# Later stores of expert outputs, earlier weights of the second expert, and bounds read inside a product

### What does this kernel compute?

```python
x = attention(q, k, v)                       # 2304 tokens x 512
do_compute = x @ w_skip > 0                  # which tokens are routed at all
logits = x[do_compute] @ w_gate              # 8 experts, the largest wins
for e in range(8):                           # w1: 512 x 1024, w2: 1024 x 512
    h = np.maximum(xc[mask_e] @ w1[e], 0.0)
    y[mask_e] = gate_w[mask_e, None] * (h @ w2[e])
out[do_compute] = xc + y
return (g(out @ w_in)) @ w_out               # g(h) = h * clip(h + 3, 0, 6) / 6
```

### What does the change do?

There are three parts. First, GpSimd issues the store of tile g - 1 only when the rows of tile g + 1 have been transposed; the store of the last tile follows behind the loop. Its semaphore s_yst gets its starting value from the zero rows written in tile 3 of the attention, no more from the third padding, which now counts on s_pad0. Second, SyncE issues the first two w1 pieces of the second expert before it waits for the first scatters, the rest of w1 and two pieces of w2 behind the load of tile 0, the other two pieces of w2 behind the scatters counted by s_scats, and the padding behind these; the weights of the third expert wait until the rows of tile 3 are loaded. Third, TensorE reads the two first bounds inside the peeled second product, behind two of its chunks.

```diff
@@ SyncE
             sp.sem_inc(s_ready, RD0)
+            for c in range(2):
+                piece_w1(sp, 1, c)
             sp.wait_ge(s_scatw, 16 * NTW)
             load_rows(sp, slice(R0, R0 + ET))
             sp.wait_ge(s_xin, 32)
-            load_w1(sp, 1)
+            for c in range(2, DC):
+                piece_w1(sp, 1, c)
+            for c in range(2):
+                piece_w2(sp, 1, c)
+            sp.wait_ge(s_scats, 16 * (NTS - NTW))
+            for c in range(2, FC // 2):
+                piece_w2(sp, 1, c)
             padding(sp, pad_rows(sp, range(2, NE)), s_padp)
-            sp.wait_ge(s_scats, 16 * (NTS - NTW))
             sp.wait_ge(s_scat, 16 * (NT - NTS))
-            sp.wait_ge(s_pad0, 16 * 2)
-            sp.wait_ge(s_yst, YS0)
+            sp.wait_ge(s_pad0, 16 * 3)
             sp.sem_inc(s_ready, RD0)
-            load_w2(sp, 1)
+            sp.wait_ge(s_xin, 4 * 32)
             load_w1(sp, 2)
             load_w2(sp, 2)
@@ GpSimd
                 if T == 3:
                     pool.wait_ge(s_const, 1)
-                    pool.dma_start(x_rows[R0:R0 + ET, :], ...).then_inc(s_open, 16)
+                    pool.dma_start(x_rows[R0:R0 + ET, :], ...).then_inc(s_yst, 16)
                 if T == 10:
-                    pool.wait_ge(s_open, 16)
+                    pool.wait_ge(s_yst, YS0)
...
-            padding(pool, [(pads[0][0], pads[0][1] + ET)], s_yst)
+            padding(pool, [(pads[0][0], pads[0][1] + ET)], s_pad0)
             pool.wait_ge(s_tbl, 1)
             bounds = first_bounds(pool)
+
+            def store(g):
+
+                pool.wait_ge(s_yc, g + 1 + YC0)
+                fixed(pool)
+                pool.indirect_dma_start(out=x_rows..., in_=yo[:, :], ...).then_inc(s_yst, 16)
+
             for e, first, end in expert_tiles(pool, bounds):
-                with pool.Fori(0, end - first) as t:
-                    pool.wait_ge(s_yc, first + t + 1 + YC0)
-                    fixed(pool)
-                    pool.indirect_dma_start(out=x_rows..., in_=yo[:, :], ...).then_inc(s_yst, 16)
+                with pool.Fori(1 if e == 0 else 0, end - first) as t:
+                    pool.wait_ge(s_xet, first + t + 2 + XT0)
+                    store(first + t - 1)
+            store(end - 1)
@@ TensorE, the peeled second product
                 last = second_of_expert(0, f)
+                if f == FC // 2:
+                    pe.wait_ge(s_tbl, 1)
+                    bounds = [0, tile_bound(pe, 1)]
+                elif f == FC - 2:
+                    bounds.append(tile_bound(pe, 2))
             last.then_inc(s_y, 1)
             pe.wait_ge(s_rkc, NG)
             pe.wait_ge(s_xin, 2 * 32)
             transpose_x()
-            pe.wait_ge(s_tbl, 1)
-            bounds = first_bounds(pe)
```

More of the change, by code:

```diff
@@ L255, in attention_moe_mlp_kernel @@
         s_pad0 = sem("s_pad0")
-        s_open = sem("s_open")
         s_padp = sem("s_padp")
@@ L767, in _ @@
                     pool.wait_ge(s_const, 1)
-                    pool.dma_start(x_rows[R0:R0 + ET, :], zrow[:, :, :].rearrange("p h c -> p (h c)")).then_inc(s_open, 16)
+                    pool.dma_start(x_rows[R0:R0 + ET, :], zrow[:, :, :].rearrange("p h c -> p (h c)")).then_inc(s_yst, 16)
                 if T == 10:
-                    pool.wait_ge(s_open, 16)
+                    pool.wait_ge(s_yst, YS0)
                 for n in scattered_in(T):
@@ L777, in _ @@
             padding(pool, pads, s_pad0)
-            padding(pool, [(pads[0][0], pads[0][1] + ET)], s_yst)
+            padding(pool, [(pads[0][0], pads[0][1] + ET)], s_pad0)
             pool.wait_ge(s_tbl, 1)
             bounds = first_bounds(pool)
-            for e, first, end in expert_tiles(pool, bounds):
-                with pool.Fori(0, end - first) as t:
-                    pool.wait_ge(s_yc, first + t + 1 + YC0)
-                    fixed(pool)
-                    pool.indirect_dma_start(out=x_rows.rearrange("n (h c) -> (n h) c", h=2),
-                                            out_offset=bass.IndirectOffsetOnAxis(ap=yrow[:, :], axis=0),
-                                            in_=yo[:, :], in_offset=None, bounds_check=2 * N - 1, oob_is_err=False).then_inc(s_yst, 16)
+            def store(g):
+                pool.wait_ge(s_yc, g + 1 + YC0)
+                fixed(pool)
+                pool.indirect_dma_start(out=x_rows.rearrange("n (h c) -> (n h) c", h=2),
+                                        out_offset=bass.IndirectOffsetOnAxis(ap=yrow[:, :], axis=0),
+                                        in_=yo[:, :], in_offset=None, bounds_check=2 * N - 1, oob_is_err=False).then_inc(s_yst, 16)
+            for e, first, end in expert_tiles(pool, bounds):
+                with pool.Fori(1 if e == 0 else 0, end - first) as t:
+                    pool.wait_ge(s_xet, first + t + 2 + XT0)
+                    store(first + t - 1)
+            store(end - 1)
             def take_tokens(G, i):
```

### What did one profiled run look like?

The page is one execution under the profiler, slowest core; times in us unless marked ns, Lnnn a source line. Parts: engine busy times, 40 slices in busy tenths (PEclk is TensorE's granted clock), DMA queues, the critical chain, the costliest instruction groups (busy, mean ns, idle before and its releaser), DMA issues.

```text
span 654.5 us, 17073 instructions
## 1 busy us (share of the span) xinstructions
PE 631.8 (97%) x6442; PEld 548.2 (84%) x6442; DVE 395.7 (60%) x1071; ACT 321.1 (49%) x674; POOL 88.8 (14%) x155
## 2 busy tenths in 40 slices
PE   7999997889999999999999999999999999999998
PEld 6888875777778777988888898888888989888986
DVE  2778877212111222787777688777776888777753
ACT  3899884111111232755554457544555575444433
POOL 4433453311011111100000003000000040000000
PEclk9999999899999999999999999999999999999999
DMA  9887897599996885222222225322222242222002
GB/s 164 178 185 181 213 275 247 192 293 329 316 326 217 286 284 182 90 65 80 81 82 65 65 65 175 101 81 80 82 65 65 65 143 83 65 66 71 27 0 97
DMA packets 115139, 93.70 MB, mean 143 GB/s; under 512 B 63676, under 2 KB 90816, under 8 KB 115072
## 3 DMA queue, kind: packets, MB, share of 16 engines
q1 hardware_dynamic: 105632, 79.80, 42.2%
q0 software_dynamic: 3408, 10.33, 4.2%
q10 hardware_dynamic: 6032, 2.68, 1.7%
HBM read 80.08 MB, written 13.11 MB: 142 GB/s over the span
## 4 chain that ended last, share of the span: by engine, by line
PE 87%; DMA 4%; ACT 3%; issue 2%; DVE 1%; SPq 1%; another core or an unknown queue 1%; ACTq 1%; DVEq 0%
PE bank L1147 31%; PE av L1089 28%; PE bank L1004 8%; PE av L1012 7%; DMA xin<-x_rows 3%; PE av L879 2%; PE bank L835 2%; PE bank L895 2%; PE bank L820 2%; ACT pr L1192 2%; PE bank L925 1%; PE av L996 1%; PE av L1076 1%; DMA qraw<-in_q 1%
## 5 line engine op out<-in xcount | busy, mean ns | idle before, releaser
L1147 PE MATMUL bank<-o_hi,g_lo 128*128 128x512 f32 x288 | 114.0, 396 | 0.0
L1147 PE MATMUL bank<-o_hi,g_hi 128*128 128x512 f32 x288 | 113.9, 395 | 0.0
L1147 PE MATMUL bank<-o_lo,g_hi 128*128 128x512 f32 x288 | 113.5, 394 | 0.0
L1089 PE MATMUL av<-xc_hi,w_hi 128*128 128x384 f32 x344 | 89.5, 341 | 0.0
L1089 PE MATMUL av<-xc_hi,w_lo 128*128 128x384 f32 x344 | 88.3, 337 | 0.0
L1089 PE MATMUL av<-xc_lo,w_hi 128*128 128x384 f32 x344 | 88.2, 337 | 0.0
L1863 DVE TENSOR_TENSOR g_lo<-act,g_hi 128x384 fp32r<-128x384 f32 x96 | 53.3, 555 | 43.6 <-ACT g_hi L1409 40.4
L1004 PEld LDWEIGHTS bank<-xeT,w1s 128*64 128x64 f32 x2176 | 71.1, 143 | 9.7 <-issue 7.5
L1004 PE MATMUL bank<-xeT,w1s 128*64 128x64 f32 x2176 | 73.7, 227 | 4.7 <-issue 4.3
L1409 ACT CAST g_hi<-act 128x384 fp32r<-128x384 f32 x96 | 49.4, 515 | 51.4 <-DVE act L1856 49.3
L1089 PEld LDWEIGHTS av<-xc_hi,w_hi 128*128 128x128 f32 x344 | 63.0, 188 | 13.2 <-DVE act L1856 0.9
(11 more groups left out here) (188 smaller groups left out, 906.7 us busy)
## 6 DMA issues: line engine op xcount, KB each, us to landing
w1s<-in_moe_w SPq DMA_DIRECT2D x32, 512.0 KB
w2s<-in_moe_w SPq DMA_DIRECT2D x32, 512.0 KB
wor<-in_moe_w_out SPq DMA_DIRECT2D x24, 512.0 KB
wir<-in_moe_w_in SPq DMA_DIRECT2D x24, 256.0 KB, 4.2
wir<-in_moe_w_in SPq DMA_DIRECT2D x48, 128.0 KB, 4.1
qraw<-in_q SPq DMA_DIRECT2D x36, 128.0 KB
vnow<-in_v SPq DMA_DIRECT2D x36, 128.0 KB
kraw<-in_k SPq DMA_DIRECT2D x34, 128.0 KB
```

Of the source, the lines that this page charges most:

```text
L1089: last = pe.matmul(into[:, 0:GN], a[it % 2][:, W_AT[w], c, :], b[:, X_AT[x], c, :], start=(n == 0 and fresh), stop=(n == 3 * XQ * len(pair ...
L1147: last = pe.matmul(bank[tile][:, :], a[c][:, i * P:(i + 1) * P], b[it % 2][:, units(it)[c], :], start=(p == 0 and c in (0, 2) and n == 0), ...
```

### How long did it take before?

| | before |
|---|---|
| median of 3 runs | 656.3 us (654.61 to 656.8) |
| the profiled execution | 656.18 us, span 654.5 us |
| TensorE busy | 631.8 us (97%) |
| VectorE, ScalarE, GpSimd busy | 60%, 49%, 14% |
| HBM traffic | 80.08 MB read, 13.11 MB written |
| stretch from 104 to 112 us: TensorE busy, granted clock | 4.87 of 8 us, 1.00 |
| stretch from 120 to 128 us | 6.12 of 8 us, 0.87 |
| stretch from 200 to 256 us | 54.99 of 56 us, 1.00 |

### Did it help?

New time over old: 0.9929, so faster.

| | before | after |
|---|---|---|
| median of 7 runs | 656.58 us (654.61 to 657.9) | 651.54 us (650.43 to 653.89) |
| ratio, with its 95% interval | | 0.9929 (0.9909 to 0.9949) |
| the profiled execution | 656.18 us, span 654.5 us | 651.28 us, span 649.5 us |
| TensorE busy | 631.8 us | 627.4 us |
| transposition of tile 3's rows starts | 141.00 us | 139.13 us |

The kernel became 5.0 us faster by the medians. The kernel after was timed twice more on other occasions: ratios 0.9961 (0.9941 to 0.9981) and 0.9928 (0.9904 to 0.9951), so between 0.4 and 0.7%.

The account below looks back on a forecast made before the run. TensorE, busy 97% of the span, was taken to bound the kernel. Gains of 1.2, 0.5 and 1.4 us made 3.1 us, less 1.2 us back, net 1.9; with a little clock 2.2 us: 654.1 us, range 651.8 to 657.0.

Parts of the forecast that it names:

- the pricing of the later store by its landing time alone: Crowded tiles: a store landing in 7.0 us misses the next second product by about 0.4 us; 0.6 us back.
- The forecast's opening step: TensorE, busy 97% of the span, bounds the kernel; only its gaps between first and fourth expert tile can be won.
- The reads of the bounds: Gap of 1.70 us before tile 1's first product: reads inside the peeled second product mostly hide; 1.2 us gained.
- every microsecond TensorE gains is carried to the end: Holds once the expert tiles run without gaps on TensorE; no separate size.
- The clock that a shorter gap might give back: Tile 1's first product, 5.50 us against 3.90 later, may regain some clock; unpriced, then a little in the total.
- The gate on yo: Tile 1's second product waited 0.50 us for yo, held by the third padding; the gate goes, 0.5 us gained.
- The earlier weights: Tile 3's x rows came 1.54 us late; moving the second expert's w2 up frees the queues, 1.4 us gained.
- The counterweight: Last two w2 pieces start where tile 1's x rows load, which may come late; perhaps 0.6 us lost.
- The strongest way to slower: Early weights delay scatters and first x rows 2 to 3 us, stores stall four or five tiles: 658.5 us; slower 0.12.

### Why was the prediction right in its direction and wrong in its cause?

The kernel was forecast 2.2 us faster, at 654.1 us with a range of 651.8 to 657.0; it became 5.0 us faster, at 651.54 us, just below the range. The direction held. Most of the gain came from something that the forecast did not contain, and the terms that it did contain came to nothing that the medians show: with the stores issued at the old time and the rest of the change kept, the kernel took 655.55 us against 656.12 (ratio 0.9995, 0.9972 to 1.0018). That the direction held is in this sense luck.

**The main cause** of the 5.0 us is that the first products became 5.2 us shorter, because no indirect store falls into them any more. In the kernel before, GpSimd handled the indirect store of each tile in the middle of TensorE's next first product (128 matmuls and as many weight loads in 3.90 us), and TensorE's issue of weight loads stopped for 0.18 to 0.35 us, each time beginning within 0.2 us of the end of GpSimd's instruction; the product mostly took 4.2 to 4.35 us. Waiting for the next transposition moves the store into the second product (32 matmuls in 3.67 us), which does not slow down. Over tiles 2 to 16 the first products shrank from 64.2 to 59.0 us, some 0.5 us of it another stop in tile 5. With the stores put back and all else of the change kept, these products took 4.18 to 4.35 us and the gain was gone, as said (the kernel after was not timed beside that run; its three ratios are 0.9928, 0.9929 and 0.9961). With one more indirect transfer per tile added to the kernel after inside the first products, these took 4.2 to 4.3 us again and the time rose by 3.2 us; an indirect one that moved no row did the same (4.0 us); a plain one of the same bytes from the same queue cost nothing (products 3.90 us).

**The step that failed** was the pricing of the later store by its landing time alone: it was counted as a cost, 0.6 us for waits for yo, the buffer of a tile's output, in crowded tiles. That size was fair (0.92 us in the kernel after; the work of 3.67, 3.90 and 0.44 us that it was set against adds up to 8.0 us, not 8.1, which changes little), but the other side was left out: 5.2 us in the first products. The forecast's opening step closed the way to it: as TensorE is busy 97% of the span, it said, only its gaps between the first tile and the fourth can be won. But the stops, in tiles 4 to 16, are too small to show in such a share, and in five of thirteen products the lines of the matmuls show no gap at all, only 4.21 to 4.28 us for the 128 of them. The rows for it were at hand: the prediction set "5.50 us where later ones take 3.90" and took 3.90 us as the length of a first product, while of the first products of tiles 2 to 16 thirteen took 4.2 us or more, and only two 3.90 us, those in which no store instruction of GpSimd ended. One product seen in a quiet place was taken for all.

**The reads of the bounds, counted 1.2 us, brought nothing.** The forecast also held that every microsecond TensorE gains is carried to the end. The gap of 1.70 us went, but TensorE then only waited longer for what came next: alone in the kernel before, the reads moved gave 0.9998 (0.9976 to 1.002), with the wait for yo grown from 0.50 to 1.26 us. In the kernel after, tile 1's first product starts at 125.86 us, before at 125.69. The clock that a shorter gap might give back, which the forecast left without a price, came in the first profile of the kernel after (the product 4.45 us at a granted clock of 1.00, before 5.50 us at 0.69), but not in two later ones (5.36 and 5.33 us at 0.71).

**The gate on yo, counted 0.5 us, went**: the second product of tile 1 waits for yo no more. It was not tried by itself.

**The earlier weights, counted 1.4 us at tile 3,** did take the wait of 1.54 us away. The counterweight was too small: 0.6 us was allowed for later rows of tile 1, and they came 1.18 us late (1.75 and 2.02 us in two other profiles), and in the first profile those of tile 2 another 1.12 us. Alone the new order gave 1.0012 (0.9993 to 1.0032), with the rows of tile 1 2.65 us late. With the last two w2 pieces sent later again (and the stores 1.3 us earlier), tile 1's rows were in time, tile 3's were 1.43 us late, and the time, 652.42 us, was that of the kernel after, 653.0 us. Tile 3 starts 1.9 us earlier in the kernel after (139.13 us against 141.00): the waits of 0.50 and 1.54 us are gone, while tile 2's rows are transposed 0.3 us later than before.

**The parts do not add up.** The later stores alone gave 0.9978 (0.9952 to 1.0005), a gain that the interval doesn't tell from none, where the whole change gave 0.9928 to 0.9961, though the first products had shrunk to 3.90 us: in the profiled execution TensorE waited 6.0 us for rows and 2.3 us for yo, which before were 2.9 and 0.5 us. A faster first product pays only if the next tile's rows are there. The order of the weights seems to help with that: the kernel after with the old order took 655.17 us, with the new one 653.0 us on the same chip. The intervals of the two overlap slightly and the profile does not show the place, so this part is likely, not shown.

**The strongest way to slower** that was named, delayed rows and four or five tiles stalled by stores, happened in part: rows of tiles 1 and 2 over 1 us late and two waits for yo. They came to less than the products gave back.

**What stays open**: what TensorE's issue and GpSimd's handling of an indirect transfer share. No releaser is shown for the gap but "issue". Open too are stops of the same look, 0.33 to 1.25 us long between two matmuls, in single first products with no end of a store near their start; they stand in profiles with early and with late stores alike.

### What carries over to other kernels?

Compare the same instruction group across tiles: a product that takes 3.90 us in two tiles and 4.3 us in the others is disturbed by something, and what the other engines did at the moment of the stop is where to look for it. A busy share of 97% does not rule such a loss out. In a kernel like this one, put the indirect transfers of GpSimd beside stretches of few, long instructions, and keep them out of those with many short ones; a plain transfer of this size needed no such care here. And price a removed gap by the wait behind it: the bound reads and the weights, each alone, moved a wait and won nothing.

### What did the runs show of the hardware?

An indirect transfer of 128 rows from GpSimd (0.97 us of GpSimd's time) lengthened a first product of TensorE with 128 weight loads and 128 matmuls of 64 columns from 3.90 us to between 4.2 and 4.35 us, also when all its row numbers were out of bounds; the stop in the weight loads (0.18 to 0.35 us in the kernel before) begins within 0.2 us of the end of GpSimd's instruction. A second product of 32 matmuls of 256 columns stayed at 3.67 us with such a transfer inside it, and so did the first product at 3.90 us with a plain transfer of 131 KB from the same queue (0.55 us of GpSimd's time).

The Trainium skill, "SBUF — State Buffer", in the section "Who interferes with whom", says of contention for SBUF's ports that a DMA never contends with a compute engine and that TensorE and ScalarE never wait on anyone. For the plain transfer the trace agrees (3.90 us). For the indirect one TensorE does lose time (4.2 to 4.35 us), and the measurement decides; whether it is lost at a port or in TensorE's issue of instructions, no run here shows. The same skill, "DMA: Bandwidth & Descriptors", in the section "SWDGE vs HWDGE vs iDMA", says that the descriptors of all transfers issued from GpSimd, direct and indirect, are written by its software; that alone cannot be what disturbs, since the direct one did not.
